# Who waits for the last scatters: GpSimd or ScalarE

## What was changed

GpSimd no longer waits for its scatters: the wait inside each nested If and the two behind them are gone. ScalarE, behind its loop over tiles, computes the number of scatters from `nt`, waits until both counts are complete, and increments a new semaphore, for which no engine waits.

```diff
-        in_tile_ok = sem("in_tile_ok")
+        in_tile_ok, all_out = sem("in_tile_ok"), sem("all_out")
...
                     tile(t)
                     if t + 1 < MAXT:
                         tiles_from(t + 1)
-                    pool.wait_ge(tile_out[t % 2], 16 * ((EARLY + t) // 2 + 1))
 
             for t in range(MINT):
                 tile(t)
             tiles_from(MINT)
-            pool.wait_ge(tile_out[0], 16 * ((EARLY + MINT + 1) // 2))
-            pool.wait_ge(tile_out[1], 16 * ((EARLY + MINT) // 2))
...
                     with act.If(flag > 0):
                         for i in range(4, PIECES):
                             split_piece(e + 1, i)
+            tiles = nt + EARLY
+            act.wait_ge(tile_out[0], (tiles + tiles % 2) * 8)
+            act.wait_ge(tile_out[1], tiles // 2 * 16)
+            act.sem_inc(all_out, 1)
```

## The computation

```python
def _moe2_ref(x, w_gate, w_output_gate, w1, w2):       # x: 1536 x 512
    e_idx = np.argmax(x @ w_gate, axis=1)
    ...
    for e in range(E):                                 # E = 8
        mask = e_idx == e
        h = np.maximum(x[mask] @ w1[e], 0.0)
        ye = h @ w2[e]
        out[mask] = gate_w[mask, None] * eom[mask, e, None] * ye
    return out.astype(np.float32)

def reference(**kwargs):
    ...
    attn_out = _attn_ref(**attn_kwargs)
    x = np.ascontiguousarray(attn_out.transpose(0, 2, 1, 3)).reshape(B * S, H * D)
    x = _moe_ref(x=x, **moe_kwargs)
    return _moe2_ref(x=x, **moe2_kwargs)
```

## The kernel as it stood

| what | before |
|---|---|
| median of three runs | 527.56 us |
| the profiled execution's own time | 527.63 us |
| its span in the trace | 525.9 us |
| TensorE busy | 514.3 us, 98% |
| GpSimd busy | 73.9 us, 14% |
| scatters of tiles from the register's count | 14, mean 1257 ns |
| scatters of early tiles | 2 |

### Profiler output for the unedited kernel

The page is one execution under the profiler, slowest core; times in us unless marked ns, Lnnn a source line. Parts: engine busy times, 40 slices in busy tenths (PEclk is TensorE's granted clock), DMA queues, the critical chain, the costliest instruction groups (busy, mean ns, idle before and its releaser), DMA issues.

```text
span 525.9 us, 8874 instructions
## 1 busy us (share of the span) xinstructions
PE 514.3 (98%) x2980; PEld 423.5 (81%) x2981; DVE 273.3 (52%) x452; ACT 199.6 (38%) x322; POOL 73.9 (14%) x80
## 2 busy tenths in 40 slices
PE   8999999999999999999999999999999999999994
PEld 7888888888878888887888887878888888888883
DVE  7766544443422222243557465836675748992331
ACT  1445444433322122243343353127172638752120
POOL 7860000000000000000000200311213122221000
PEclk9999999999999999999999999999999999999998
DMA  8972423221300000181232417243847565950000
GB/s 335 409 286 71 151 81 98 103 62 35 144 1 0 2 0 1 57 303 40 82 119 81 150 71 254 70 155 109 283 142 251 172 226 196 359 195 27 20 20 2
DMA packets 27220, 67.89 MB, mean 129 GB/s; under 512 B 3184, under 2 KB 3312, under 8 KB 27188
## 3 DMA queue, kind: packets, MB, share of 16 engines
q1 hardware_dynamic: 24404, 59.33, 32.3%
q0 software_dynamic: 2640, 7.61, 4.0%
q10 hardware_dynamic: 144, 0.52, 0.3%
HBM read 59.05 MB, written 9.44 MB: 130 GB/s over the span
## 4 chain that ended last, share of the span: by engine, by line
PE 96%; DVE 2%; DMA 1%; issue 0%; POOL 0%; ACT 0%; DVEq 0%; POOLq 0%
PE bank L1142 25%; PE bank L1227 25%; PE bank L1316 17%; PE bank L1303 17%; PE bank L1116 5%; PE bank L1190 2%; PE bank L1127 2%; PE bank L1180 1%; PE bank L1202 1%; PE bank L1250 1%; DMA lam_sb<-in_lam 1%; DVE sc L744 0%; DVE dmask L729 0%; DVE mask_mul L726 0%; DVE pow_mul L734 0%
## 5 line engine op out<-in xcount | busy, mean ns | idle before, releaser
L1142 PE MATMUL bank<-x,win 128*128 128x512 f32 x576 | 139.5, 392 | 0.0
L1227 PE MATMUL bank<-wout,hsplit 128*128 128x512 f32 x576 | 137.4, 389 | 0.0
L1142 PEld LDWEIGHTS bank<-x,win 128*128 128x128 f32 x576 | 107.2, 188 | 23.9 <-issue 2.0
L1227 PEld LDWEIGHTS bank<-wout,hsplit 128*128 128x128 f32 x576 | 108.1, 188 | 22.4
L1316 PE MATMUL bank<-wexp,h2T 128*128 (+1 forms) x384 | 97.6, 400 | 0.0
L1303 PE MATMUL bank<-wexp,xsT 128*128 (+1 forms) x384 | 94.9, 395 | 0.7 <-DVE xsT L895 0.7
L1303 PEld LDWEIGHTS bank<-wexp,xsT 128*128 128x128 f32 x384 | 70.6, 188 | 15.0 <-DVE xsT L895 1.1
L1316 PEld LDWEIGHTS bank<-wexp,h2T 128*128 128x128 f32 x384 | 69.4, 188 | 14.6 <-issue 2.4
L910 DVE TENSOR_TENSOR hsplit<-sq_h,hsplit 128x512 fp32r<-128x512 f32 x48 | 33.2, 692 | 78.8 <-ACT hsplit L621 78.7
L905 DVE TENSOR_TENSOR sq_h<-bank,relu_h 128x512 f32<-128x512 f32 x48 | 33.1, 691 | 58.6 <-ACT relu_h L612 58.6
L621 ACT CAST hsplit<-sq_h 128x512 fp32r<-128x512 f32 x48 | 29.8, 621 | 87.7 <-PE bank L1227 81.7
(11 more groups left out here) (179 smaller groups left out, 376.9 us busy)
## 6 DMA issues: line engine op xcount, KB each, us to landing
raw_e<-in_moe_w SPq DMA_DIRECT2D x64, 512.0 KB, 4.8
kv_n<-in_kv_rows SPq DMA_DIRECT2D x12, 512.0 KB, 6.0
qk_t<-in_qk_cols SPq DMA_DIRECT2D x11, 512.0 KB, 6.0
raw_in<-in_moe_w_in SPq DMA_DIRECT2D x16, 256.0 KB, 2.9
raw_out<-in_moe_w_out SPq DMA_DIRECT2D x16, 256.0 KB, 2.6
x_rows<-y_sb SPq DMA_DIRECT2D x12, 256.0 KB, 2.7
x_early<-y_sb SPq DMA_DIRECT2D x8, 256.0 KB, 2.9
qk_t<-in_qk_cols ACTq DMA_DIRECT2D x1, 512.0 KB, 3.6
```

The source lines that it names most:

```text
L1142: last = nc.tensor.matmul(bank[kt % 2][:, :], win[:, kt, a, j, :], x[:, blk, c, j, :], start=(j == 0 and (a, c) == THREE[0]), stop=(j == J ...
L1227: last = nc.tensor.matmul(bank[4 + r][:, :], hsplit[:, kt % 2, a, r * P:(r + 1) * P], wout[:, kt, c, :], start=(kt == 0 and (a, c) == THRE ...
```

## A guess before measuring

The prediction took GpSimd's tail as the bound: landing, 0.9 us unwinding and 2.767 us DRAIN in series. With the DRAIN directly behind the scatter, 520.81 + 2.77 + 0.23 ends near 523.8, 2.1 us less: 525.5 us, range 524.7 to 527.1.

## Timing with the edit

The kernel needs nearly the same time, 0.35% less.

| what | before | after |
|---|---|---|
| median | 527.02 us (526.46 to 527.76, 8 runs) | 525.46 us (524.52 to 526.17, 8 runs) |
| ratio to before | | 0.9965, 95% interval 0.9956 to 0.9975 |
| span of the profiled execution | 525.9 us | 523.6 us |
| TensorE busy | 514.3 us | 513.9 us |
| start of VectorE's last y | 518.28 us | 518.11 us |

The kernel became faster by 0.35% (0.25% to 0.44%), 1.8 us by the ratio, with an interval of 1.3 to 2.3 us. In the two profiled executions the tail is 2.1 us shorter (7.62 - 5.49), which lies within that interval.

A forecast was written before the change was run, and what follows sets the result against it.

The forecast's parts named there:

- The sum: Tail of the kernel: span ends near 523.8 instead of 525.9, 2.1 us less, so 527.56 becomes about 525.5 us.
- The unwinding, 0.9 us, hidden beside the scatter: GpSimd's way out of the nested Ifs, 0.9 us, would be over by about 520.5, while the last scatter runs.
- The landing, about 1.2 us, hidden beside the DRAIN: Last scatter ends at 520.81 and lands at about 522.03; GpSimd's DRAIN no longer stands behind that landing.
- The DRAIN as 2.77 us behind the scatter's end: GpSimd's DRAIN at the kernel's end starts behind the last scatter and ends at 520.81 + 2.77 = 523.58.
- The DRAIN as a fixed price: GpSimd's final DRAIN costs 2.77 us whether or not the scatter has landed; the sum assumed it, but left it open.
- a DRAIN that holds for the landing and pays its 2.77 us only then: GpSimd's final DRAIN: end at 525.0, 0.9 us less, 526.7 us, counted as no change; chance 0.15.
- Slower through a DRAIN that grows with a transfer under way: GpSimd's final DRAIN grows to say 6 us with a transfer outstanding, giving 528.7 us; slower had chance 0.04.
- ScalarE off the path: At the end, ScalarE's wait ends at 522.03, increment and 8 ns DRAIN by about 522.3; register work while idle from 516.2.

## Afterwards

### Why the prediction was right, and where its picture of the DRAIN was short

**The main cause.** GpSimd's DRAIN at the end of the block takes 2.77 us behind a scatter, and before the change it started only when the last scatter had landed and the nested Ifs had been left, at 522.9 us. With the wait on another engine it starts at 519.60, while the scatter runs, and is over at 523.41. The change didn't make the DRAIN or the landing shorter; it put the landing (1.4 us, with the 0.1 us from it to the DRAIN) beside the DRAIN, and took the way out of the Ifs (0.75 us) off the path. From the start of VectorE's last y to the end, below "the tail", it is 5.5 us instead of 7.6, and the kernel takes 0.9965 of the time (0.9956 to 0.9975). That it doesn't take another engine to wait is shown by a kernel in which GpSimd waits itself, behind a DRAIN of its own that starts with the scatter under way: 0.9966 (0.9956 to 0.9977), though with a tail 0.5 us longer, as its register work and a second DRAIN stand behind the first. The same kernel without that DRAIN: 0.9992 (0.9982 to 1.0001).

**The sum.** The prediction took 2.1 us off a span of 525.9, to 523.8, and gave 525.5 us. The span came to 523.6 and the median to 525.46. Beside the median of before measured in the same series, 527.02, that is 1.6 us, and by the ratio 1.8 us (1.3 to 2.3). The tail alone gives 2.1 us, as summed. That the two absolute times agree to 0.04 us is in part luck: the prediction started from a median of three runs, 527.56, and from 527.02 the same sum gives 524.9.

**The unwinding, 0.9 us, hidden beside the scatter: right.** With GpSimd waiting behind the Ifs instead of in them, the DRAIN started 0.1 us behind the landing and the tail was 0.75 us shorter. With the branches taken ahead of the landing, between 519.8 and 520.3 us, the tail was that of the kernel after, 5.5 us. The kernel after doesn't even take them: with nothing left behind the inner If, its DRAIN begins 0.17 us behind the last branch. The count was wrong by one: the prediction read five branches from 522.1 to 522.5, and there are four, since the two lines that it added up both hold the one at 522.4. The 0.9 us was read from the landing to the DRAIN's start and didn't depend on the count.

**The landing, about 1.2 us, hidden beside the DRAIN: right.** The scatter's end is at 520.63 and its landing at 521.85, so 1.2 us of waiting went under the DRAIN. Where the wait stood flat on GpSimd the tail was 1.4 us longer than after: these 1.2 us, and 0.1 us from the landing to the DRAIN's start, to within the rounding.

**The DRAIN as 2.77 us behind the scatter's end: right in size.** 2.78 us in the kernel after, 2.77 us in the one with two DRAINs (518.85 + 3.81 = 522.66, the scatter over at 519.89).

**The DRAIN as a fixed price: not so.** The prediction's sum took it as one and left open, at 0.15, a DRAIN that holds for the landing and pays its 2.77 us only then, with an end at 525.0 us; that form is refuted, as the end came at 523.6. But the price isn't fixed. At the program's start, behind memsets, GpSimd's DRAIN takes 0.19 us, and right behind another DRAIN 0.04 us. And it gets longer with a late landing. With a 4.19 MB transfer issued behind the scatter and landing at 532.0, it took 13.4 us and ended 1.4 us behind the landing; with a scatter held up to 530.6 by another engine's traffic it took 12.3 us and again ended 1.4 us behind. All the runs with a scatter or a transfer since the last DRAIN fit one reading: the DRAIN ends at the latest of three times, 2.77 us behind its start, 2.77 us behind the end of GpSimd's last instruction, and about 1.4 us behind the last landing. In the kernel after the second is 523.40 and the third about 523.3 us. So the sum held with the landing's term missing, because a scatter that lands 1.2 us behind its end is just short enough; that was luck, as no row of before showed it. By this reading a scatter that lands later costs the difference. The landing records lean to the second as what set the end of this run: the DRAIN ends 1.53 us behind the last of them in the kernel after and in the two in which the branches are kept or a second DRAIN is added, but 1.44 and 1.40 us behind it in the two with late landings. With one execution of each of those two that is a hint and no proof. Whether a DRAIN waits for the landing or is slowed by the traffic ahead of it is open too.

**Slower through a DRAIN that grows with a transfer under way** was named, with 528.7 us. A DRAIN that grows does exist, by the two runs with late landings, but it grows with the time to the landing, and here that is 2.2 us. The Trainium skill, page "DMA: Bandwidth & Descriptors", section "Anatomy of one DMA — SWDGE (gpsimd) path", puts most of a fixed cost of about 2 us into the confirmation that the last byte has landed. The trace agrees in size, with 2.2 us from issue to landing for the last scatter, but not in the share. In the kernel after the scatter is issued at 519.65, its 80 packets run from 521.21 to 521.55, and the last landing record is at 521.87: 1.56 us pass ahead of the first packet, 0.98 of them while GpSimd works on the scatter, and only 0.67 us from there to the landing.

**ScalarE off the path: right.** Its wait passed at 521.9 and its DRAIN at 522.0, 1.4 us before GpSimd's end; its register work took 0.15 and 0.09 us at 516.1 and 516.3, with the engine idle. How long the kernel takes with no wait on any engine wasn't run.

### What to carry to other kernels

Look at the end of the block on every engine and not only at the last arithmetic: here GpSimd's DRAIN cost 2.77 us behind its last scatter, beside 8 to 17 ns on TensorE, ScalarE and VectorE, and it was worth 1.4 us to let the landing pass beside it instead of ahead of it. Either another engine waits for GpSimd's last transfers, or GpSimd does, with a DRAIN of its own ahead of the wait; they measured 0.9965 and 0.9966, with a tail of 5.5 and 6.0 us. Keep the wait: that the DRAIN alone may stand for it isn't shown by two runs with late landings. Branches and register work of the issuing engine belong ahead of the last wait, where they hide beside the transfer (0.75 us here), and not behind it.

### What the runs showed of the hardware that was not expected

- A second DRAIN on GpSimd with nothing issued since the first took 41 ns, against 2.77 us (3.81 us with the rest of the scatter) for the first. At the program's start, behind four memsets, the DRAIN took 0.19 us and ended within 0.1 us of the last memset, so the price doesn't come with every kind of work. Whether it hangs on the indirect DMA, on any DMA that the engine issues, or on other work wasn't tried.
- GpSimd's DRAIN lasts on while a late transfer is under way, up to 13.4 us here, and in two runs ended 1.4 us behind the landing. Whether a transfer of another engine alone would hold it is open: in the run meant to tell, both landed between 530.4 and 530.7 us.
- Under 4.19 MB of another engine's traffic, issued 0.8 us earlier, the scatter of 80 small packets landed after 10.8 us instead of 2.2 us.
